# An output stored dimension first and by quarters, with sums and normalisation hops at other steps of a fused attention and expert kernel

## The edit

- The output is stored as (512, 2304) straight out of `yacc`, and the host's return value is its transpose. Transposes, copies and their semaphores go. Chunks 0 and 1 are one DMA each, behind the last `add_y` of their last round; chunk 2 goes by quarters, behind steps 1, 4, 5 and 6 of the last round.
- Sums of x made by VectorE are reordered so that S1 = a21 + a22 comes first, then S2 = S1 - a11, then T = a22 - S2 in a11, then a12 - S2. They stand at other places: for chunk 2 the first two in window 0 at step 0, else at step 4 as before; the third at step 6; the fourth in the next window at step 0. The high and low part of piece 2 move from step 5 to step 6.
- Hops stand at (14,4), (14,6), (15,1), (15,3), (15,5), (16,0), (16,2), (16,4). ScalarE's Exp and the first `rows_then_parts` stand earlier in window 14, `gate_work(w, 0)` stands ahead of `add_y(before, 0)`, and `x_piece(w, 0)` behind `lo(before, 4)`.

```diff
-        for at, step in ((3, 0), (4, 1), (5, 2), (6, 3)):
+        for at, step in ((3, 0), (4, 1), (6, 2), (6, 3)):
             XPREP[w][at].append((cc, step))
...
-        XSUMS[w][4] = [(cc, 0), (cc, 1)]
-        XSUMS[w][5] = [(cc, 2), (cc, 3)]
+
+        XSUMS[0 if cc < CHUNKS else w][0 if cc < CHUNKS else 4] = [(cc, 0), (cc, 1)]
+        XSUMS[w][6] = [(cc, 2)]
+        XSUMS[w + 1][0] = [(cc, 3)]
...
-    SINK_HOPS = [(MAX_WINDOW + (i + 3) // 4, 2 * ((i + 3) % 4)) for i in range(SINKHORN_STEPS)]
+
+    SINK_HOPS = [(MAX_WINDOW, 4), (MAX_WINDOW, 6), (MAX_WINDOW + 1, 1), (MAX_WINDOW + 1, 3), (MAX_WINDOW + 1, 5),
+                 (MAX_WINDOW + 2, 0), (MAX_WINDOW + 2, 2), (MAX_WINDOW + 2, 4)]
...
-            rows = out.rearrange("(t p) d -> t p d", p=TT)
-            for t in range(TILES):
-                sp.wait_ge(out_placed, t + 1)
-                sp.dma_start(rows[t], outst[0:TT, t % OUT_SLOTS, :]).then_inc(stored[t % OUT_SLOTS], 16)
-            for s in range(OUT_SLOTS):
-                sp.wait_ge(stored[s], 16 * len(range(s, TILES, OUT_SLOTS)))
+
+            rows = out.rearrange("(k p) n -> p k n", p=P)
+            for c1 in range(CHUNKS - 1):
+                wait_y(sp, ROUNDS - CHUNKS + c1, 6)
+                sp.dma_start(rows[:, :, c1 * CT:(c1 + 1) * CT], yacc[:, :, c1 * CT:(c1 + 1) * CT]).then_inc(stored, 16)
+            for quarter, step in ((H11, 1), (H22, 4), (H21, 5), (H12, 6)):
+                th, kh = quarter // 2, quarter % 2
+                first = (CHUNKS - 1) * CT + th * HT
+                wait_y(sp, ROUNDS - 1, step)
+                sp.dma_start(rows[:, 2 * kh:2 * kh + 2, first:first + HT], yq(CHUNKS - 1, quarter)).then_inc(stored, 16)
+            sp.wait_ge(stored, 16 * (CHUNKS + 3))
...
                 x_piece(2)
+                if w == MAX_WINDOW:
+                    act.wait_ge(shift_placed, 1)
+                    nc.scalar.activation(gate[:], gate[:], ACT.Exp, bias=gate_shift[0:TT, :]).then_inc(gate_exped, 1)
                 weights(3)
...
                 x_piece(4)
-                if w == MAX_WINDOW:
-                    act.wait_ge(shift_placed, 1)
-                    nc.scalar.activation(gate[:], gate[:], ACT.Exp, bias=gate_shift[0:TT, :]).then_inc(gate_exped, 1)
...
-                    dve.wait_ge(x_lo_done, XINDEX[cc, 0] + 1)
-                    nc.vector.tensor_tensor(a11, a11, a21, ALU.subtract).then_inc(x_added_dve, 1)
+                    nc.vector.tensor_tensor(a21, a21, a22, ALU.add).then_inc(x_added_dve, 1)
                 if i == 1:
                     dve.wait_ge(x_added_dve, m + 1)
-                    nc.vector.tensor_tensor(a21, a21, a22, ALU.add).then_inc(x_added_dve, 1)
+                    if m > 0:
+
+                        dve.wait_ge(x_lo_done, XINDEX[DVE_SUMS[m // 4 - 1], 2] + 1)
+                    nc.vector.tensor_tensor(pair2(s2_place), a21, a11, ALU.subtract).then_inc(x_added_dve, 1)
                 if i == 2:
...
+                    dve.wait_ge(x_lo_done, XINDEX[cc, 0] + 1)
+                    dve.wait_ge(x_added_dve, m + 2)
+                    nc.vector.tensor_tensor(a11, a22, pair2(s2_place), ALU.subtract).then_inc(x_added_dve, 1)
...
-                if w == MAX_WINDOW and at == 4:
+                if w == MAX_WINDOW and at == 3:
                     dve.wait_ge(gate_exped, 1)
                     rows_then_parts(0)
...
+                gate_work(w, 0)
+                if down:
                     add_y(before, 0)
-                x_piece(w, 0)
-                gate_work(w, 0)
                 if up:
                     add_c(r, 1, 1, H11)
                 if down:
                     lo(before, 4)
+                x_piece(w, 0)
...
                 x_piece(w, 3)
+                gate_work(w, 3)
                 if up:
                     add_c(r, 4, 3, H22)
-                gate_work(w, 3)
+                gate_work(w, 4)
...
-                    else:
-                        for t in range(3 * step, min(3 * step + 3, (CHUNKS - 1) * CHUNK_TILES)):
-                            turn_out(t)
                     if w >= 1:
                         down_step(w - 1, step)
-            for t in range((CHUNKS - 1) * CHUNK_TILES, TILES):
-                turn_out(t)
...
-    shape = (b * s, inputs["moe2_w2"].shape[2])
+    shape = (inputs["moe2_w2"].shape[2], b * s)
...
-    return result.results[0]["out_dram"]
+    return np.ascontiguousarray(result.results[0]["out_dram"].T)
```

More of the change, by code:

```diff
@@ L228, in d_banks, with spare, hop_spare, c_spare @@
             return ps[:, 4 + 2 * s:6 + 2 * s, 0:HT]
-        def spare(r, j, a, b):
-            return ps[:, 2 * (r % 2) + j, a:b]
-        def c_spare(r, a, b):
-            return ps[:, 2 * (r % 2):2 * (r % 2) + 2, a:b]
+        def spare(r, step, j, a, b):
+            return ps[:, 2 * ((r + step) % 2) + j, a:b]
+        def hop_spare(w, step):
+            return spare(w, step, 0, HT + TT + 4 * step, HT + TT + 4 * step + E)[0:TT, :]
+        def c_spare(r, step, a, b):
+            s = (r + step) % 2
+            return ps[:, 2 * s:2 * s + 2, a:b]
         def score_ps(u):
@@ L308, in build_program @@
         y_scaled = sem("y_scaled")
-        out_turned = sem("out_turned")
-        out_placed = sem("out_placed")
-        stored = [sem(f"stored{s}") for s in range(OUT_SLOTS)]
+        stored = sem("stored")
         def unit(n, lag):
@@ L847, in _ @@
                 x_piece(6)
-                if w == ROUNDS:
-                    for t in range(TILES):
-                        act.wait_ge(out_turned, t + 1)
-                        if t >= OUT_SLOTS:
-                            act.wait_ge(stored[t % OUT_SLOTS], 16 * (t // OUT_SLOTS))
-                        nc.scalar.activation(outst[0:TT, t % OUT_SLOTS, :], ps[0:TT, t % 4, :], ACT.Copy) \
-                            .then_inc(out_placed, 1)
         @block.vector
@@ L1066, in gate_work @@
                     dve.wait_ge(c_snap, 3 * w + 1)
-                    nc.vector.tensor_reduce(all_max[:], spare(w, 0, HT, HT + TT)[0:1, :], AX.X, ALU.max,
+                    nc.vector.tensor_reduce(all_max[:], spare(w, 0, 0, HT, HT + TT)[0:1, :], AX.X, ALU.max,
                                             negate=True).then_inc(all_maxed, 1)
@@ L1284, in hop @@
                         for kt in range(KT):
[L1285 removed]
+                            nc.tensor.matmul(spare(w, step, 0, HT + t * E, HT + (t + 1) * E)[0:TT, :],
                                              yacc[:, kt, c1 * CT + t * TT:c1 * CT + (t + 1) * TT], wg[:, kt, :],
@@ L1293, in hop @@
                     pe.wait_ge(all_maxed, 1)
-                    nc.tensor.matmul(spare(w, 0, HT + TT, HT + TT + 1)[0:TT, :], ones[0:1, 0:TT], all_max[:],
+                    nc.tensor.matmul(spare(w, step, 0, HT + TT, HT + TT + 1)[0:TT, :], ones[0:1, 0:TT], all_max[:],
                                      start=False, stop=True, skip_group_check=True).then_inc(max_spread, 1)
@@ L1298, in hop @@
                     pe.wait_ge(col_parted, kk + 1)
-                    nc.tensor.matmul(spare(w, 0, HT + TT + 4 * step, HT + TT + 4 * step + E)[0:TT, :], ones[0:TT, 0:TT],
-                                     col_part[0:TT, :], start=False, stop=True, skip_group_check=True) \
-                        .then_inc(col_summed, 1)
+                    nc.tensor.matmul(hop_spare(w, step), ones[0:TT, 0:TT], col_part[0:TT, :], start=False, stop=True,
+                                     skip_group_check=True).then_inc(col_summed, 1)
                 if (w, step) == P_HOP:
@@ L1304, in hop @@
                     for i in range(2):
-                        last = nc.tensor.matmul(spare(w, i, HT, HT + TT)[0:TT, :],
+                        last = nc.tensor.matmul(spare(w, step, i, HT, HT + TT)[0:TT, :],
                                                 gate[:].rearrange("p e t -> p (e t)")[:, i * TT:(i + 1) * TT],
@@ L1317, in hop_read @@
                     pe.wait_ge(shift_placed, 1)
-                past = (w, step - 2) if step >= 2 else (w - 1, 6) if step == 1 else None
+                past = (w, step - 2) if step >= 2 else (w - 1, step + 5)
                 if past in SINK_HOPS:
@@ L1323, in hop_read @@
                     pe.wait_ge(p_placed, 1)
-            def turn_out(t):
-                c1 = t // CHUNK_TILES
-                if t >= 4:
-                    pe.wait_ge(out_placed, t - 3)
-                if t == 0:
-                    wait_f(pe, ROUNDS - 1, 4)
-                if t % CHUNK_TILES == 0:
-                    wait_y(pe, ROUNDS - CHUNKS + c1, 6)
-                for kt in range(KT):
-                    last = nc.tensor.transpose(ps[0:TT, t % 4, kt * P:(kt + 1) * P],
-                                               yacc[:, kt, t * TT:(t + 1) * TT], ident[:])
-                last.then_inc(out_turned, 1)
             EARLY = 2
```

44 lines of the change are left out of this document (20 added, 24 removed).

## The program it belongs to

```python
attn = windowed softmax(q k^T / 8) v      # 4 batches, 8 heads, 576 tokens, window 64
x = attn as (2304, 512)
h = x @ w_in                              # 512 -> 2048
x = ELU(h) @ w_out                        # 2048 -> 512
P = exp(x @ w_gate - max)                 # 2304 x 8
for _ in range(8):                        # eight normalisation steps
    P /= P.sum(1) + 1e-9                  # rows
    P /= P.sum(0) + 1e-9                  # columns, over all tokens
    P *= N / E
out = sum over e of P[:, e] * (relu(x @ w1[e]) @ w2[e])   # E = 8, F = 1024
```

## Baseline

| | us |
|---|---|
| median of 3 runs | 1971.92 |
| the profiled execution's own time | 1971.78 |
| its span, first to last instruction | 1970.0 |
| TensorE busy in it | 1918.8 (97%) |
| VectorE busy in it | 1529.7 (78%) |
| ScalarE busy in it | 862.5 (44%) |
| mean granted TensorE clock | 0.987 |

### Profiler output for the unedited kernel

The page is one execution under the profiler, slowest core; times in us unless marked ns, Lnnn a source line. Parts: engine busy times, 40 slices in busy tenths (PEclk is TensorE's granted clock), DMA queues, the critical chain, the costliest instruction groups (busy, mean ns, idle before and its releaser), DMA issues.

```text
span 1970.0 us, 31559 instructions
## 1 busy us (share of the span) xinstructions
PE 1918.8 (97%) x11736; PEld 1885.3 (96%) x11736; DVE 1529.7 (78%) x1839; ACT 862.5 (44%) x1425; POOL 651.0 (33%) x511
## 2 busy tenths in 40 slices
PE   8888999999998999999999999999999999999998
PEld 6678999999998999999999999999999999999997
DVE  6967778777878788787787787787787787787784
ACT  7766656554555342342333343343333243343333
POOL 6642332332241334333423324323423324323300
PEclk9989999999999999999999999999999999999999
DMA  9973665663454666666576666666666666666553
GB/s 253 271 270 144 236 213 206 208 214 132 166 208 171 215 225 220 218 221 230 194 242 216 213 217 221 212 213 238 210 223 216 215 219 212 211 226 235 185 185 97
DMA packets 97256, 414.77 MB, mean 211 GB/s; under 512 B 10064, under 2 KB 10064, under 8 KB 97104
## 3 DMA queue, kind: packets, MB, share of 16 engines
q1 hardware_dynamic: 97104, 412.74, 61.6%
HBM read 374.88 MB, written 37.82 MB: 209 GB/s over the span
## 4 chain that ended last, share of the span: by engine, by line
PE 89%; DVE 5%; issue 2%; ACT 2%; POOL 1%; DMA 1%; ACTq 0%; DVEq 0%; SPq 0%; POOLq 0%
PE ps L1226 28%; PE ps L1228 28%; PE ps L1230 28%; PE ps L1188 1%; PE ps L1285 1%; PE ps L1214 1%; PE ps L1204 1%; DVE hb L979 1%; DMA scratch<-k_dram 1%; ACT ss L725 1%; DVE hb L934 1%; DVE xs L869 0%; ACT pb L742 0%; ACT pb L737 0%; DVE hb L913 0%
## 5 line engine op out<-in xcount | busy, mean ns | idle before, releaser
L725 ACT ACTIVATE ss<-hb 128x768 fp32r<-128x768 f32 x420 | 347.6, 843 | 603.9 <-DVE hb L986 282.7
L1226 PE MATMUL ps<-xs,w1t 128*128 128x384 f32 x1680 | 569.0, 339 | 16.1 <-DVE hb L979 12.6
L1226 PE MATMUL ps<-ss,w2t 128*128 128x384 f32 x1680 | 575.6, 343 | 0.6 <-DVE yacc L1006 0.6
L1230 PE MATMUL ps<-ss,w2t 128*128 128x384 f32 x1680 | 573.9, 342 | 0.0
L1228 PE MATMUL ps<-ss,w2t 128*128 128x384 f32 x1680 | 573.8, 342 | 0.0
L1230 PE MATMUL ps<-xs,w1t 128*128 128x384 f32 x1680 | 566.7, 337 | 0.0
L1228 PE MATMUL ps<-xs,w1t 128*128 128x384 f32 x1680 | 566.6, 337 | 0.0
L1006 DVE TENSOR_TENSOR yacc<-ps,yacc 128x768 f32<-128x768 f32 x396 | 378.2, 955 | 205.9 <-PE ps L1230 198.3
L906 DVE TENSOR_TENSOR ss<-hb,ss 128x768 fp32r<-128x768 f32 x420 | 398.1, 952 | 23.9 <-ACT ss L725 13.6
L548 POOL TENSOR_TENSOR w1t<-wraw,w1t 128x512 fp32r<-128x512 f32 x140 | 186.8, 1345 | 511.6 <-DVE ss L906 325.3
L1226 PEld LDWEIGHTS ps<-xs,w1t 128*128 128x128 f32 x1680 | 318.5, 190 | 18.1 <-issue 15.8
(11 more groups left out here) (95 smaller groups left out, 1381.2 us busy)
## 6 DMA issues: line engine op xcount, KB each, us to landing
xs<-x_store SPq DMA_DIRECT2D x388, 768.0 KB, 4.3
wraw<-moe_w_dram SPq DMA_DIRECT2D x32, 1024.0 KB, 6.9
x_store<-xs SPq DMA_DIRECT2D x32, 768.0 KB, 3.9
pb<-p_store SPq DMA_DIRECT2D x24, 384.0 KB, 3.9
x_store<-w2t SPq DMA_DIRECT2D x10, 768.0 KB, 4.1
scratch<-q_dram SPq DMA_DIRECT2D x16, 288.0 KB, 5.3
scratch<-k_dram SPq DMA_DIRECT2D x16, 288.0 KB, 8.3
scratch<-v_dram SPq DMA_DIRECT2D x16, 288.0 KB, 8.2
```

The costliest lines, as they stand in the source:

```text
L725: nc.scalar.activation(ss[:, step, 0, :], hq(r, HOME[step]), ACT.Copy).then_inc(s_hi_done, 1)
L1226: nc.tensor.matmul(bank, w_parts[:, step, 0, cols], hi, start=step in FRESH and kt == 0, stop=False, skip_group_check=True)
L1230: last = nc.tensor.matmul(bank, w_parts[:, step, 1, cols], hi, start=False, stop=kt == 1, skip_group_check=True)
```

## Forecast, written ahead of the run

TensorE, busy for 97% of the span, was taken as the bound. Gains of 14.3 + 1.6 + 1.3 + 3.6 = 20.8 us off the profiled 1971.8 us gave 1951.0 us, range 1943.0 to 1958.0 us.

## Timing with the edit

Run time went down by 1.1%.

The changed kernel takes **1949.91 us** (median of 4 runs, 1947.36 to 1950.41) against 1971.86 us for the kernel before, run beside it: a ratio of 0.9886 (95% interval 0.9869 to 0.9903), 22.0 us faster. The forecast was 1951.0 us. The profiled execution of the changed kernel happens to be the quickest of the four, 1947.36 us; so between the two traces lie 24.4 us of span (1970.0 to 1945.6), 2.4 us more than between the medians. Its mean granted clock is 0.993, that of the three others 0.988 or 0.989: it had fewer stretches at half clock.

The account below looks back on a forecast made before the run.

Parts of the forecast that it names:

- Part 1: Output without transposes and copies, window 60 to the end: 14.3 us won, bounds 11.4 to 15.5 us.
- Part 2: Chunk 2's sums, windows 0 to 2: 1.6 us won, between 0 and 3.6 us.
- Part 3: Sums of the ELU output, windows 11 to 14: 1.3 us won, between 0 and 2.4 us.
- Part 4: Normalisation, windows 14 to 16: 2.1 + 8.7 - 7.2 = 3.6 us won.
- The one at (16,4): Normalisation hop at step 4 of window 16: stays where it was, with its 2.6 us wait and slow clock.
- the maximum: Window 14: TensorE's wait of 1.72 us for `all_max` goes, 2.1 us won.
- the first hop: Middle of up step 4, window 14: TensorE waits 4.4 to 4.7 us, plus 2.8 us slow clock; costs 7.2 us.
- the hops of step 0: Windows 15 and 16: waits of 2.5 and 2.7 us go, each with 1.7 us of slow clock; 8.7 us won.
- Only the end counts: Rival: new waits and slow clock eat the gains of parts 2 to 4; 1957.5 us, chance 0.19.
- The first hop finds its sums ready: Rival: the order around window 14 step 3 is misread, the 7.2 us don't come; 1943.8 us, chance 0.12.
- Slower, by the stores: Rival: small-piece stores behind 1937.4 us take 90 us, the end is near 2029 us; chance 0.03.
- The hops only shift their wait: Rival: as the only-the-end rival, but with part 4 at zero; 1954.6 us, inside the range, no chance of its own.

Follow-up runs that it names:

- the swap: Against the changed kernel, VectorE's first row and column sums of window 14 stand ahead of piece 6's low part: 1944.75 us (0.9868).
- part 4 alone: The kernel before with only the normalisation hops' new places and two edits that go with them: 1968.54 us (0.9991).

## Review

### Why the prediction was right, and where it was not

The total was 1.1 us off (1951.0 for 1949.91), but the terms were less good than the sum, and that the misses nearly cancel is luck. By the traces (of the changed kernel there are two):

| part | forecast | first trace | second trace | alone, by medians |
|---|---|---|---|---|
| 1, output | 14.3 | 14.8 | 14.8 | 14.3 |
| 2, sums of chunk 2 | 1.6 | 4.7 | 4.9 | 6.0 with part 3 |
| 3, sums of the ELU output | 1.3 | 2.4 | -0.3 | |
| 4, normalisation | 3.6 | 1.9 | 2.8 | 2.5 |

**Part 1** came as worked out. The gaps in window 60 are 1.22, 0.28 and 0.28 us (forecast 1.3, 0.5, 0.5). (With the quickest store the bound is 15.3 us by its own terms, not 15.5.) The term that was mis-sized is the last store: 2.4 us for a forecast 3.1, so a 384 KB store takes no longer than the 192 KB ones of the earlier trace rows, and the point between the two rows was the wrong reading; size began to count above that. The last `add_y` was forecast to end at 1945.5 and ended at 1942.71:

```profile
1941.75 0.96 DVE L1007 TENSOR_TENSOR yacc<-ps,yacc 128x768 f32<-128x768 f32 x1 [1.12 <-PE ps L1233]
```

That difference comes from the parts ahead of it. The rival of slow stores fell: 1.5 MB in 5.3 us is almost 300 GB/s, far above the 85 GB/s from which it would have decided.

**Part 2** was mis-sized by 3.1 us, in two terms. The first is VectorE's chain, which ran ahead of the forecast times, by these rows:

```profile
165.53 0.95 DVE L868 TENSOR_TENSOR xs<-yacc,xs 128x768 fp32r<-128x768 f32 x1
...
173.07 0.95 DVE L980 SCALAR_TENSOR_TENSOR hb<-pb,ps 128x768 f32<-128x768 f32 x1
...
188.22 0.95 DVE L1007 TENSOR_TENSOR yacc<-ps,yacc 128x768 f32<-128x768 f32 x1
```

`act_f(1, 3)` ended at 174.02 (forecast 175.3) and `add_y(1, 1)` at 189.17 (191.1), so the waits were 0.92 and 2.04 us instead of 1.7 and 2.9. The second term is the 1.7 us of clock that I charged to the wait of 2.9 us: behind 2.04 us there was no half clock. That was partly luck. Eight more traces have the same wait, 2.03 to 2.08 us, behind the same code: in four of them it had half clock behind it (0.68 over 5.4 us) and in four not.

The prediction weighed the Trainium skill ("SBUF — State Buffer", section Who interferes with whom) by the sum that took 1.93 us beside GpSimd, and only VectorE was given the delay. The fourth sum, for which the delay was feared, kept its 0.94 us; the `lo` ahead of it took 1.41. The traces show that the delay can also go the other way. `x_lo` started at 165.53, ahead of GpSimd's sum, and kept its 0.95 us (2.05 us before, at 168.75, which would be most of why the chain ran ahead), and the GpSimd operation took 1.94 us, where others of its size took 1.30 and 1.38 (rows above):

```profile
165.69 1.94 POOL L543 TENSOR_TENSOR wraw<-wraw 128x512 f32<-128x512 f32 x1 [2.67 <-DVE hb L980]
```

In the kernel that held GpSimd back, the two multiplications that stood alone took 0.36 and 0.35 us. The rule of the Trainium skill in that section, that the engine which issued first keeps the ports for its whole instruction and the other blocks, agrees with both.

**Part 3** can't be judged to 1 us: 2.4 us in one trace, -0.3 in the other, for a forecast of 1.3. The chain was right. The waits were 2.01 and 1.83 us for 1.8 and 3.1, and the second one is shorter by the half clock that stood between the two; where there was none it was 3.07 us. Some 1.5 us of the gain in both traces is not the change's: before, a hop of the gate's logits in window 11 had half clock behind it (down step 4 at 469.91, up step 5 at 473.42), after it had not (464.47 and 466.56). Only the PSUM bank of that hop differs between the two kernels, and the kernel with the gate's work first, with the same code there as the changed one, did have half clock behind it. That is the kind of difference by which the profiled execution of the changed kernel is the quickest of its four.

**Part 4** has the step that failed: "The one at (16,4) stays where it was, with its wait of 2.6 us and its clock." It cost more than before, 2.4 us by one trace and 1.2 by the other. 1.1 us of that is the wait, 2.57 us with the old hops (the kernel before, the output alone, the sums alone) and 3.67 to 3.69 us in each of the six traces with the new ones and this hop at (16,4) that keep GpSimd's order. The rest is the clock, which is no fixed price: from up step 4 to window 17 the old wait costs 2.8, 4.2 and 5.7 us in its three traces, the new one 5.4 to 6.8 us. I had not asked what is ahead of the hop on VectorE, once TensorE comes to it earlier in its chain. `columns(6)`, which the last hop rests on, stands at step 2 of window 16 in both kernels, queued behind `add_y(15, 1)`, `add_y(15, 2)` and the `lo` after them. The changed kernel:

```profile
634.42 2.01 DVE L1007 TENSOR_TENSOR yacc<-ps,yacc 128x768 f32<-128x768 f32 x2
636.35 0.95 DVE L905 TENSOR_TENSOR ss<-hb,ss 128x768 fp32r<-128x768 f32 x1
```

so it starts at 637.22, 1.14 us ahead of up step 4 (638.36). In the kernel before it started 2.27 us ahead of that step (648.09 and 650.36), and these are its rows:

```profile
637.69 0.96 DVE L1006 TENSOR_TENSOR yacc<-ps,yacc 128x768 f32<-128x768 f32 x1 [2.62 <-PE ps L1230]
...
646.35 0.96 DVE L1006 TENSOR_TENSOR yacc<-ps,yacc 128x768 f32<-128x768 f32 x1 [0.30 <-PE ps L1230]
...
648.09 0.15 DVE L1042 TENSOR_SCALAR col_norm<-ps 96x8 f32<-96x8 f32 x1
```

Before, TensorE had just lost 4.5 us at the hop (16,0), and VectorE had caught up: it stood idle for TensorE 2.62 and 0.30 us. In the changed kernel that wait is gone, and VectorE has no idle time from 618.76 us to the last column part. The 1.1 us by which it comes later are the growth of the wait, 2.57 to 3.68 us. That this queue is the cause is argued from the rows; what the runs show is that the wait comes with the new hops even without the new sums, goes with one step more of room, and shrinks when GpSimd is held back.

The other terms of part 4 held: the maximum 2.2 us for 2.1, the first hop -6.9 and -7.3 for -7.2 (its wait 4.91 and 4.52 us for 4.4 to 4.7, the clock 2.0 and 2.8 us for 2.8), the hops of step 0 9.0 us for 8.7. And the reason given for the first hop's wait, `x_lo` of piece 6 ahead of the row sums, is shown by the swap.

**The rivals.** *Only the end counts* (1957.5 us) fell: the output alone gave 14.3 us and the two other parts 6.0 and 2.5 us on their own. *The first hop finds its sums ready* (1943.8 us) was wrong for this kernel, and a fair forecast of the kernel with the swap (1944.75 us), though there too the hop waited, 1.85 us. *Slower, by the stores* fell in part 1. *The hops only shift their wait* (1954.6 us) is not met: part 4 alone is 2.5 us, but its interval reaches down to nothing.

### What to carry to other kernels

A work item put earlier on an in-order engine moves everything behind it, so for each wait that the change leaves "where it was", write out what now stands ahead of the operation that ends it. Where a hop on TensorE waits for a chain of small operations, give the hop one step more of room, or put the chain ahead of large operations that themselves wait: here two such lines gave 12 us. A wait that is taken away also takes away the time in which the other engine caught up, so look at the next wait on the same chain. Forecast a wait together with a range for the clock behind it; at the one place where both were run, one long wait was dearer than two short ones. And compare the same stretch in several traces of one kernel before a difference of 1 or 2 us is put down to the code.

### What was not expected of the hardware

- **The clock isn't a fixed function of the wait.** Behind attention, waits of 3.4 us and more had half clock behind them in every trace of this case. Shorter ones had it or not, with the same code: 2.57 us at (16,4) had it in the kernel before and had not with the output alone (1.00 over 5.2 us); 2.03 to 2.08 us in window 2 had it in four traces of nine; 1.74 to 1.88 us at the first hop had it in four of six. Behind 1.72 us and less there was none. It began up to some 1.7 us behind the end of the wait. It also came with no long wait at all, behind some of the gate's logits hops (32 small matmuls, 2.8 us).
- **Runs of one kernel spread with it, but not only with it.** With one store for chunk 2 the mean clock was 0.994 in the two runs of 1944.3 us and 0.988 in that of 1953.79 us, 6.9 us above their median. But two runs of the kernel before on one chip, 1970.29 and 1976.18 us, both had 0.988.
- **A tiny VectorE operation can be held for a whole GpSimd operation.** A `tensor_scalar` on 96x8 elements (0.17 us elsewhere) took 1.06 us beside a GpSimd operation of 1.30 us and ended with it (639.04 and 639.02 us, in the kernel that held GpSimd back). One on 96x24 took 1.19 us for 0.17. The row sums and reciprocals between them kept their 0.61 and 0.30 us.
- **A store's time from SBUF hardly grows up to 384 KB**: 2.1 to 2.5 us for 192 KB, 2.4 us for 384 KB, 5.3 us for 1.5 MB as the last store (8.6 us for the first one, beside other transfers).
